# First MLP of an attention + two-MLP kernel: scores and attend of neighbouring tiles back to back, the k-v product behind the next MLP products

### Which function is being tuned?

```python
for t in range(S):
    cur = np.einsum('bhd,bhe->bhde', u[None] * kt, vt)
    y[:, :, t] = np.einsum('bhd,bhde->bhe', rt, state + cur)
    state = w[None, :, :, None] * state + np.einsum('bhd,bhe->bhde', kt, vt)
...
h = x @ w_in;  g = np.maximum(h, 0) ** 2;  x = g @ w_out       # first MLP
h = x @ w_in2; g = h - np.tanh(h);         out = g @ w_out2    # second MLP
```

### What does the change do?

Scores of tile 4 stay at step 0. Then, at steps 1, 4, 7 and 10 of a block, TensorE runs the scores of tile T+1 and at once the attend products of tile T, then `second1`, and only then the k-v product of tile T. That product now also waits for the mask of tile T+1, which reads the same PSUM tensor. The other engines' programs are put in the matching order: diagonal and mask of T+1 and both halves of the x split of T fall in the same step, decay, products and bonus of tile T+2 two steps later, the scaling of k one step ahead. A load of `tt` waits only for attend, the load of `nat` behind it also for the k-v product.

```diff
@@ -201,26 +201,22 @@
             return s_stage2[n % 3], 16 * (n // 3 + 1)
 
 
-        def scores_at(i, n):
-            return TPB * (i + 1) + n // 3 if i < BLOCKS - 1 and n < 12 and n % 3 == 0 else None
-
-        def y_at(i, n):
-            return scores_at(i, n - 1)
-
-        def x_low_at(i, n):
-            return scores_at(i, n - 2)
+        def slot_at(i, n):
+
+            return TPB * (i + 1) + n // 3 if 0 <= i < BLOCKS - 1 and n % 3 == 1 and 0 <= n < 12 else None
+
+        def update_at(i, n):
+            return slot_at(i, n - 1)
+
+        def decay_k_at(i, n):
+            return slot_at(i, n + 1)
 
         def prepare_at(i, n):
 
-            if n == FT - 1:
-                return scores_at(i + 1, 0)
-            return scores_at(i, n + 1)
-
-        def products_at(i, n):
-
-            if n >= FT - 2:
-                return scores_at(i + 1, 0) if n == FT - 2 else None
-            return scores_at(i, n + 2)
+            T = slot_at(i, n - 2)
+            if i == 0 and n == 0:
+                return TPB + 1
+            return T + 2 if T is not None and T + 2 < TILES else None
 
 
         SPLIT1_AT = {1: 3, 3: 4, 4: 5, 7: 6, 8: 7}
@@ -250,11 +246,10 @@
 
             def load_tile(T):
                 before = T - 2 if T > 5 else T - 4
+                sp.wait_ge(s_y, before + 1)
+                load_tt(T)
                 if before < LAST_KV:
                     sp.wait_ge(s_kv, before + 1)
-                else:
-                    sp.wait_ge(s_y, before + 1)
-                load_tt(T)
                 load_nat(T)
 
             sp.dma_start(w_pow[:, 0, :], w_col).then_inc(s_w, 16)
@@ -363,12 +358,10 @@
             for i in range(BLOCKS):
                 for n in range(FT):
                     m = FT * i + n
-                    T = prepare_at(i, n)
+                    T = decay_k_at(i, n)
                     if T is not None:
                         decay_k(T)
-                    if i == 0 and n == 0:
-                        decay_k(TPB)
-                    T = products_at(i, n)
+                    T = prepare_at(i, n)
                     if T is not None:
                         products(T)
                     if m + LAG < STEPS:
@@ -499,12 +492,13 @@
             for i in range(BLOCKS):
                 for n in range(FT):
                     m = FT * i + n
-                    T = scores_at(i, n)
-                    if T is not None:
-                        diagonal(T)
+                    T = slot_at(i, n)
+                    if m == 0:
+                        diagonal(TPB)
+                    if T is not None and T + 1 < TILES:
+                        diagonal(T + 1)
                     if m + LAG < STEPS:
                         hi1(m + LAG)
-                    T = y_at(i, n)
                     if T is not None:
                         x_high(T)
                     if i == 0 and n in SPLIT1_AT:
@@ -550,9 +544,8 @@
 
             def score(T):
                 pe.wait_ge(s_dec, T + 1)
-                before = T - 1 if T < TPB else T
-                after(pe, s_scm, before)
-                after(pe, s_state, min(before, LAST_KV))
+                after(pe, s_scm, T - 1 if T < TPB else T)
+                after(pe, s_state, min(T if T == TPB else T - 1, LAST_KV))
                 rT, kT, dst = rT_of(T), kT_of(T), sc_ps(T)
                 for a in range(PAIRS):
                     for g in range(2):
@@ -590,12 +583,17 @@
                                        skip_group_check=True)
                         opened[quad] = True
                 mm.then_inc(s_y, 1)
-                if T < LAST_KV:
-                    pe.wait_ge(s_kd, T + 1)
-                    for a in range(PAIRS):
-                        mm = pe.matmul(sc_ps(T)[:, VW * a:VW * a + VW], k_of(T)[:, P * a:P * a + P], v[:, a, :],
-                                       start=True, stop=True)
-                    mm.then_inc(s_kv, 1)
+
+            def key_value(T):
+                if T >= LAST_KV:
+                    return
+                if T >= TPB:
+                    pe.wait_ge(s_scm, T + 2)
+                pe.wait_ge(s_kd, T + 1)
+                for a in range(PAIRS):
+                    mm = pe.matmul(sc_ps(T)[:, VW * a:VW * a + VW], k_of(T)[:, P * a:P * a + P], v_of(T)[:, a, :],
+                                   start=True, stop=True)
+                mm.then_inc(s_kv, 1)
 
             def first1(m):
                 i, f = divmod(m, FT)
@@ -672,12 +670,16 @@
             score(0)
             score(1)
             attend(0)
+            key_value(0)
             score(2)
             attend(1)
+            key_value(1)
             score(3)
             attend(2)
+            key_value(2)
             stay_warm(8)
             attend(3)
+            key_value(3)
             stay_warm(12)
             for m in range(LAG):
                 first1(m)
@@ -688,11 +690,16 @@
                         first1(m + LAG)
                     else:
                         first2(m + LAG - STEPS)
-                    if scores_at(i, n) is not None:
-                        score(scores_at(i, n))
-                    if y_at(i, n) is not None:
-                        attend(y_at(i, n))
+                    T = slot_at(i, n)
+                    if m == 0:
+                        score(TPB)
+                    if T is not None:
+                        if T + 1 < TILES:
+                            score(T + 1)
+                        attend(T)
                     second1(m)
+                    if T is not None:
+                        key_value(T)
             for m in range(STEPS):
                 if m + LAG < STEPS:
                     first2(m + LAG)
@@ -842,15 +849,18 @@
             for i in range(BLOCKS):
                 for n in range(FT):
                     m = FT * i + n
-                    T = x_low_at(i, n)
+                    T = update_at(i, n)
                     if T is not None:
-                        x_low(T)
                         update_state(T)
                     if m + LAG < STEPS:
                         act1(m + LAG)
-                    T = scores_at(i, n)
+                    T = slot_at(i, n)
+                    if m == 0:
+                        mask(TPB)
                     if T is not None:
-                        mask(T)
+                        if T + 1 < TILES:
+                            mask(T + 1)
+                        x_low(T)
                     T = prepare_at(i, n)
                     if T is not None:
                         decay(T)
```

### What does the profiler show before the change?

The page is one execution under the profiler, slowest core; times in us unless marked ns, Lnnn a source line. Parts: engine busy times, 40 slices in busy tenths (PEclk is TensorE's granted clock), DMA queues, the critical chain, the costliest instruction groups (busy, mean ns, idle before and its releaser), DMA issues.

```text
span 935.2 us, 13868 instructions
## 1 busy us (share of the span) xinstructions
PE 901.3 (96%) x5340; PEld 739.3 (79%) x5340; DVE 589.1 (63%) x789; ACT 453.5 (48%) x852; POOL 479.9 (51%) x370
## 2 busy tenths in 40 slices
PE   5889999999999999999999999999999999999998
PEld 5767888888888888888888788788788788788786
DVE  6368645545554554454356587687687687687675
ACT  3333413222321322232223677677677677677674
POOL 5444344425334432433346777566566566566564
PEclk8799999999999999999999999999999999999999
DMA  6343111210211121120113000000000000000000
GB/s 250 129 180 138 53 52 53 105 53 21 84 53 53 53 105 53 29 78 25 78 61 108 1 1 1 34 1 1 34 0 1 34 1 1 34 1 1 35 0 34
DMA packets 12162, 47.49 MB, mean 51 GB/s; under 512 B 1472, under 2 KB 1600, under 8 KB 12096
## 3 DMA queue, kind: packets, MB, share of 16 engines
q1 hardware_dynamic: 12096, 46.60, 13.6%
HBM read 41.88 MB, written 4.72 MB: 50 GB/s over the span
## 4 chain that ended last, share of the span: by engine, by line
PE 80%; DVE 8%; ACT 4%; issue 3%; POOL 3%; DMA 1%; POOLq 0%; DVEq 0%; ACTq 0%
PE acc L542 13%; PE acc L544 12%; PE acc L543 12%; PE hid L543 9%; PE hid L544 9%; PE hid L542 9%; PE sc L542 3%; PE sc L543 3%; PE sc L544 3%; PE sc L560 3%; PE y L588 2%; PE sc L596 2%; PE y L574 2%; POOL area L340 1%; POOL g_l L345 1%
## 5 line engine op out<-in xcount | busy, mean ns | idle before, releaser
L329 POOL TENSOR_TENSOR g_l<-g_f,g_h 128x512 fp32r<-128x512 f32 x96 | 131.6, 1372 | 277.4 <-ACT g_h L413 277.4
L542 PE MATMUL acc<-g_h,wout_h 128*128 128x512 f32 x576 | 230.3, 400 | 13.1 <-DVE x2T L840 10.1
L544 PE MATMUL acc<-g_h,wout_l 128*128 128x512 f32 x576 | 225.8, 392 | 0.0
L543 PE MATMUL acc<-g_l,wout_h 128*128 128x512 f32 x576 | 225.2, 391 | 0.0
L413 ACT ACTIVATE g_h<-g_f 128x512 fp32r<-128x512 f32 x96 | 60.7, 632 | 315.9 <-DVE g_f L763 299.4
L340 POOL TENSOR_TENSOR area<-area 128x512 f32<-128x512 f32 x96 | 125.6, 1309 | 120.7 <-ACT area L430 120.7
L761 DVE TENSOR_SCALAR g_f<-hid 128x512 f32<-128x512 f32 x96 | 66.2, 690 | 164.4 <-PE hid L544 161.4
L542 PE MATMUL hid<-x_h,win_h 128*128 128x512 f32 x432 | 168.4, 390 | 1.4 <-DVE g_f L761 1.4
L543 PE MATMUL hid<-x_l,win_h 128*128 128x512 f32 x432 | 168.1, 389 | 0.0
L544 PE MATMUL hid<-x_h,win_l 128*128 128x512 f32 x432 | 168.0, 389 | 0.0
L345 POOL TENSOR_TENSOR g_l<-g_f,g_h 128x512 fp32r<-128x512 f32 x96 | 131.2, 1366 | 28.0 <-ACT g_h L445 27.8
(11 more groups left out here) (105 smaller groups left out, 1163.6 us busy)
## 6 DMA issues: line engine op xcount, KB each, us to landing
x2T<-in_nat SPq DMA_DIRECT2D x13, 672.0 KB, 5.1
area<-in_nat SPq DMA_DIRECT2D x11, 672.0 KB, 5.0
x2T<-in_tt SPq DMA_DIRECT2D x12, 512.0 KB, 3.8
area<-in_tt SPq DMA_DIRECT2D x11, 512.0 KB, 3.6
out<-x2T SPq DMA_DIRECT2D x18, 256.0 KB, 2.1
x2T<-in_win SPq DMA_DIRECT2D x4, 768.0 KB, 7.8
x2T<-in_wout SPq DMA_DIRECT2D x4, 768.0 KB, 5.0
area<-in_win SPq DMA_DIRECT2D x4, 768.0 KB, 4.2
```

Source lines behind the costliest of these rows:

```text
L329: pool.tensor_tensor(g_l[:, m % 4, :], g_f[:, m % 2, :], g_h[:, m % 4, :].bitcast(F32), ALU.subtract).then_inc(s_gl1, 1)
L542: pe.matmul(dst, wh, xh, start=first, stop=False)
L543: pe.matmul(dst, wh, xl, start=False, stop=False)
L544: return pe.matmul(dst, wl, xh, start=False, stop=last)
```

### How fast was the old version?

| | before |
|---|---|
| median of 3 runs | 936.95 us (936.81 to 939.05) |
| profiled execution: its own time, its span | 937.0 us, 935.2 us |
| TensorE busy | 901.3 us, 96% |
| VectorE, GpSimd, ScalarE busy | 63%, 51%, 48% |
| chain that ended last | TensorE 80%, VectorE 8%, ScalarE 4%, issue 3%, GpSimd 3%, DMA 1% |
| longest waits of TensorE in total | 10.1 us at `acc` in the second MLP, 8.3 us at scores, of them 6.0 us at one tile of the start |

### What happened to the run time?

New time over old: 0.9966, so close to no change.

| | before | after |
|---|---|---|
| median of 20 runs each | 938.05 us (936.66 to 939.63) | 935.07 us (933.22 to 936.56) |
| ratio, 95% interval | | 0.9966 (0.9959 to 0.9973) |
| profiled execution: its own time, its span | 937.0, 935.2 us | 935.07, 933.3 us |
| TensorE busy | 901.3 us | 896.0 us |
| VectorE, GpSimd busy | 589.1, 479.9 us | 594.5, 492.9 us |

The kernel became 3.0 us faster, 0.34%. The prediction's 935.4 us stood on the first three runs of the kernel before, whose median of 936.95 us was 1.1 us under the one of 20 runs; what it forecast was a gain of 1.55 us.

What follows compares the result with a forecast made beforehand. The prediction took TensorE, busy 96% of the time, to set the pace in the first MLP and over nearly the whole span. It summed 936.95 - 3.0 (joins) + 1.5 (early stall) = 935.4 us, range 932.0 to 939.0.

Steps and rivals of the forecast that it cites:

- TensorE bounds the first MLP, so only its joins and new waits count: First MLP: TensorE busy 96% of the time, so the change acts only through its time at joins or a created wait.
- One departure from the small tiles saved for each tile, about 0.20 us, for 20 tiles: Steady tiles: scores run straight into attend, so small tiles are left once, not twice, saving about 0.20 us per tile.
- The 0.20 us of issue time: Before the k-v product, where 32-column tiles give way to full ones: 0.20 us, taken as the price of one departure.
- k-v between wide matmuls gives 0.05 us back: k-v product, now with wide matmuls on both sides: estimated to give 0.05 us back, net saving 0.15 us per tile.
- The mask leaves k-v 2 us of slack: k-v waits for the next tile's mask: mask 3.12 us, k-v 5.1 us after the wide matmuls, 2 us of slack.
- The tighter loads fit in the steady stretch: Loads: a tile is prepared two steps after the attend that frees its buffer, not four; this fits when steady.
- An early stall of 1.5 us, once, behind tile 6's late load: Early part: tile 6's load issues only at 71.26 us, its mask wanted two steps earlier; one stall of 1.5 us.
- Slower if each tile's mask came late, 943 us: Every mask 0.3 us late costs 6 us, early stall 4 us more, saving lost: 943 us; slower by over 0.3%: 0.14.
- The sum, -3.0 + 1.5: Whole kernel: 3.0 us saved over 20 tiles, 1.5 us early stall added, from 936.95 to 935.4 us.
- The likeliest class, within 0.3%: Whole kernel's time within 0.3% of before, chance 0.53; faster by over 0.3% had 0.33, slower 0.14.

### Why was the prediction right in direction and too small in the gain?

The main cause of the gain is that the scores of one tile and the attend of the tile before it run back to back, which spares TensorE one change from small tiles to full ones and one back. A pair saves 0.234 us (over the matmuls of eight tiles the trace took 161.65 us where it was 163.52 us), 4.4 us over 19 pairs; delayed loads, masks and a decay in block 0, the first of the six, take 2.65 us of it back. With nine of the MLP's wide matmuls (128x512) put back between scores and attend in blocks 1 to 4 alone, and everything else as changed, the kernel took 937.81 us, ratio to the kernel before 0.9995 (0.9986 to 1.0005), and the eight tiles took 163.52 us again. With the k-v product moved alone it took 938.63 us, ratio 1.0001 (0.9992 to 1.001).

- *TensorE bounds the first MLP, so only its joins and new waits count.* Right: VectorE became 5.4 us and GpSimd 13.0 us busier, and the kernel faster.
- *One departure from the small tiles saved for each tile, about 0.20 us, for 20 tiles.* Right in mechanism, mis-sized, and priced from the wrong row. The 0.20 us of issue time stood between attend and k-v, and it is still there, now between attend and the wide matmuls: from the start of attend's second group of matmuls to the next matmul it was 0.98 us and is 0.99 us. What goes is the other pair of changes, between scores and attend: 0.32 in place of 0.23 us from the last wide matmul to the first small one, 0.34 in place of 0.23 us behind the first wide one, and some 0.04 us over the next ones. That a price of 0.20 us from one place came near 0.23 us at another is in part luck. Against the kernel with the k-v product moved alone (163.84 us for the eight tiles) the join is worth (163.84 - 161.65) / 8 = 0.27 us. The pairs are 19, not 20, as tile 4's scores and tile 23's attend stay alone. The Trainium skill, "TensorEngine Tiling (Array Packing)", section "Key Properties", says that a change of the tiling mode drains the engine; on entry the traces agree, as k-v, a full 128x128 tile like the wide ones, enters behind them without any gap. On return it is not shown that the drain is all of the price: behind k-v, which changes no mode, the first wide matmul is followed after 0.31 us too.
- *k-v between wide matmuls gives 0.05 us back.* Right in size, 0.04 us a tile with k-v moved alone, though no row stood behind the estimate. Only the 16 tiles 4 to 19 have a k-v product, not 20.
- *The mask leaves k-v 2 us of slack.* Right in the steady stretch: the mask ended at 150.91, k-v started at 153.03 us, 2.1 us.
- *The tighter loads fit in the steady stretch.* Right, by less than it sounds: the decay of a tile ended at 164.09 us and its scores started at 164.23.
- *An early stall of 1.5 us, once, behind tile 6's late load.* The step that failed most. At that place, tile 5's k-v product waiting for tile 6's mask, it was 1.2 us, and the chain was the one named. But 0.2 us came at the next k-v, and 1.7 us at the scores of tile 8, which the prediction did not price: VectorE's split of the last weight unit ended late, at 112.2 us, and pushed the activation and then the decay behind it, which took 2.02 us beside GpSimd's products where the same decay took 1.22 us before. Less the 0.5 us of a stall that went, 2.65 us. With tile 6 loaded earlier and that split a step later the waits went down to 0.4, 0.2 and 0.2 us, 0.5 us came at tile 7's k-v product, and the trace was 1.8 us faster near the end of the first MLP.
- *Slower if each tile's mask came late, 943 us.* Did not occur: the only waits for a mask at k-v were those two of block 0. Its terms do not give that time either: 6 and 4 us on 936.95 us, with the saving lost, are 947 us.
- *The sum, -3.0 + 1.5.* By the traces it was -4.4 + 2.65 = -1.8 us, as the matched wide matmuls show (from the first one to number 1728, near the end of the first MLP, 474.71 us where it was 476.49 us). Two errors in opposite senses left the sum nearly right. The timed gain is 3.0 us. One profile on each side can't settle the other 1.2 us: the profiled execution of before, at 937.0 us, was 1.0 us under its median, and half-clock spells in the second MLP, which come and go between executions, cost 1.6 us each. The predicted time of 935.4 us also owes its closeness to a base that was 1.1 us low. The likeliest class, within 0.3%, was missed by little.

### What carries over to other kernels?

Where TensorE is the bound, count its changes of tile shape as well as its small matmuls: here work of small tiles was cheaper together, and moving a full-tile product in among wide ones cost 0.04 us. Price a change from a place where it stands alone (entry and exit against the undisturbed rhythm), and subtract only the place that really goes. When the order of one engine is moved, walk through the start of the pipeline too, where weight loads and splits are still in the queue: the steady stretch had slack, the first block had none and lost more than half of the saving.

### What did the runs show of the hardware?

- A change between small tiles and wide matmuls cost about 0.09 us on entry (0.32 us from start to start in place of 0.23) and 0.11 us behind the first wide matmul (0.34 us), and the next wide ones kept a spacing of 0.23 to 0.24 us for about 1.5 us before they fell to 0.227 us. The k-v product, a full tile, cost nothing on entry (0.23 us) and 0.08 us behind the first wide one (0.31 us).
- The same decay on VectorE (128x1024, two inputs from SBUF) took 1.21 to 1.22 us in every steady tile before, and 2.03 to 2.04 us in nine of the fourteen steady tiles after, where it now meets GpSimd's products. In one of them it started at 162.06 us, GpSimd's product ended at 163.00 us, and it ended at 164.09 us. The Trainium skill, "SBUF — State Buffer", sections "Who interferes with whom" and "Summary: rules for kernel authors", says that a VectorE instruction with two SBUF inputs and a GpSimd instruction that reads SBUF contend for a shared pair of ports, and that the second one to issue is blocked until the first finishes. The trace agrees nearly: the decay ended 1.09 us after the product, a little less than its own 1.22 us.

```profile
161.66 1.34 POOL L313 TENSOR_TENSOR x2T<-x2T,area 128x384 f32<-128x384 f32 x1
162.06 2.03 DVE L721 TENSOR_TENSOR x2T<-x2T,area 128x1024 f32<-128x1024 f32 x1
162.97 2.26 POOL L324 TENSOR_TENSOR g_l<-g_f,g_h 128x512 fp32r<-128x512 f32 x1
```

- At block boundaries of the second MLP TensorE waits 2 us for `acc`. Behind some of these waits it ran at half clock, 1.2 in place of 2.4 GHz, and behind others it did not, in the same trace. In the kernel before it did at 600 us (busy time of TensorE by stretch: stretch, length, busy, granted clock, DMA share, GB/s):

```profile
600.50:603.50 3.00, 3.00 (x9) 0.51 0.47 175
603.50:606.50 3.00, 3.00 (x15) 1.00 0.00 0
```

  From wide matmul number 1728, near the end of the first MLP, to the last one the eight traces took 408.4 us (one of them, with one such spell in the second MLP), 410.0 us (four, with two) or 411.6 us (three, with three), so a spell costs 1.6 us. Which waits had a spell behind them differed between two executions of the changed kernel (at 665 and 870 us in one, at 733 and 870 us in the other). A gain of 1 us upstream can thus be hidden or doubled in one execution.
